# Attention and the MLP in one block: attention unrolled, the first MLP products between its last steps, w_in's chunks moved

## The edit

Attention and the later stages become one function, `program`, with one block: no barrier lies between them, and their SBUF and PSUM places are fixed by hand so that attention's buffers lie in room that the MLP uses later (w_out's halves, x2, g2, y_sb, table). Attention's 24 steps are written out on every engine; no loop over batches is left. The further edits:

- SyncE loads the values of step s-2 in step s throughout, and w_in's chunk s-5 in step s, in steps 5 to 20, through three buffers. ScalarE rounds chunk s-4 in step s, GpSimd splits it in its turn s, one chunk a step in 16 steps in a row.
- w_out's chunks 0 and 1, noise and the gate weights are issued after the last values; then the 18 blocks of zeros; then w_out's chunks 2 to 15.
- ScalarE splits x for tile 0 in steps 20 to 23 and rounds w_out's chunk 0 in step 23. VectorE takes the low parts in steps 21 to 23 and after the output of step 20.
- TensorE's first products of chunks 0, 1 and 2 stand between its last attention steps. VectorE's and ScalarE's work of chunks 0 and 1 is placed between attention's last copies.
- The second products of chunks 0 and 1 both follow the first product of chunk 3.
- The routing tables are prepared in chunk 8 of tile 0; the dummy cosine is gone; ScalarE waits for the zeros after tile 0.

```diff
+            for s in range(2, STEPS):
+                if s >= 3:
+                    sp.wait_ge(qkt_done, s - 2)
+                load_rows(sp, s, q, q_raw)
+                load_rows(sp, s, k, k_raw)
+                load_v(s - 2)
+                if 0 <= s - 5 < CHUNKS:
+                    load_w(s - 5)
...
+            load_v(STEPS - 2)
+            load_v(STEPS - 1)
+
+            sp.wait_ge(wlo_done, CHUNKS)
+            load_wo(0)
+            load_wo(1)
...
+            sp.wait_ge(zeroed, 3)
+            for n in range(NB):
+                sp.dma_start(out[n * P:(n + 1) * P, :], zero[:]).then_inc(out_zero, 16)
+            for f in range(2, FC):
+                load_wo(f)
```

TensorE:

```diff
+            for s in range(STEPS):
+                transpose_qk(s)
+                if s >= 1:
+                    scores(s - 1)
+                if s >= 3:
+                    transpose_prob(s - 3)
+                if s >= 4:
+                    weigh_values(s - 4)
+            scores(STEPS - 1)
+            transpose_prob(STEPS - 3)
+            weigh_values(STEPS - 4)
+            pe.wait_ge(wlo_done, CHUNKS)
+            pe.wait_ge(exp_done, STEPS - 1)
+            first(0, 0)
+            transpose_prob(STEPS - 2)
+            first(0, 1)
+            weigh_values(STEPS - 3)
+            transpose_prob(STEPS - 1)
+            weigh_values(STEPS - 2)
+            first(0, 2)
+            weigh_values(STEPS - 1)
+
             tile(0)
```

ScalarE:

```diff
+            for s in range(STEPS):
+                copy_q(s)
+                if s >= 2:
+                    exps(s - 2, 1)
+                if 0 <= s - 4 < CHUNKS:
+                    round_w(s - 4)
+                if s == STEPS - DC:
+                    act.wait_ge(o_evac, NT)
+                if s >= STEPS - DC:
+                    split_x(0, (s - STEPS + DC,))
+                if s == STEPS - 1:
+                    round_wo(0)
+                if s >= 1:
+                    exps(s - 1, 0)
+            exps(STEPS - 2, 1)
+            exps(STEPS - 1, 0)
+            exps(STEPS - 1, 1)
+
+            turn(0, 0)
+            act.wait_ge(cst, 32)
+            round_wo(1)
             tile(0)
+            act.wait_ge(out_zero, 16 * NB)
```

VectorE, after its 24 steps (each: `copy_k`, `most`, `copy_prob`, `over_sums`, `copy_o`, and in steps 21 to 23 one `split_x`):

```diff
+            most(STEPS - 1)
+            copy_prob(STEPS - 3)
+            over_sums(STEPS - 2)
+            copy_o(STEPS - 4)
+            split_x(0, (DC - 1,))
+            over_sums(STEPS - 1)
+            whole(0, 0)
+            coarse(0, 0)
+            copy_prob(STEPS - 2)
+            fine(0, 0)
+            copy_o(STEPS - 3)
+            gates(0, 0)
+            copy_prob(STEPS - 1)
+            whole(0, 1)
+            coarse(0, 1)
+            fine(0, 1)
+            copy_o(STEPS - 2)
+            gates(0, 1)
+            copy_o(STEPS - 1)
             tile(0)
```

More of the change, by code:

```diff
@@ L138, in build @@
         idx_x = sb("idx_x", [P, 1], I32)
[L139 to L145, removed]
@@ L497, in split_product @@
+        program(nc, q, k, v, w_in, w_out, w_gate, w_noise, noise, w1, w2, const, at, ident, small, bfc, sm, xT,
+                wgt, [a - 4 * WE for a in w_end], raw, ybuf, table, slotw, gidx, sidx, plan, x_row, idx_x, out)
 def split_product(nc, psum, stationary, moving, start, stop):
@@ new lines, in first @@
+            def first(i, f):
+                if not (isinstance(i, int) and i == 0) or f >= 2:
+                    pe.wait_ge(g_done, FC * i + f - 1)
+                for d in range(DC):
+                    if f == 0:
+                        pe.wait_ge(xlo_done, DC * i + d + 1)
+                    x = split_product(nc, psH[:, f % 2, 0:TT], [w[:, d, f * P:(f + 1) * P] for w in win],
+                                      [x[:, d, :] for x in x2], d == 0, d == DC - 1)
+                x.then_inc(h_done, 1)
+                return x
@@ L770, in tile @@
                         second(i, f - 2)
-                    elif not first and f == 0:
+                    elif f == 0:
                         second(i - 1, FC - 1)
@@ L776, in tile @@
                         transpose_x(0)
-                    if not first:
+                    if not start:
                         route(i - 1, f)
@@ new lines, in whole, with coarse @@
+            def whole(i, f):
+                m = FC * i + f
+                dve.wait_ge(turns_done, m + 1)
+                nc.vector.tensor_scalar(turns, turns, ROUND, -ROUND, ALU.add, ALU.add).then_inc(whole_done, 1)
+            def coarse(i, f):
+                m = FC * i + f
+                dve.wait_ge(whole_done, m + 1)
+                nc.vector.scalar_tensor_tensor(out=angle[:], in0=turns, scalar=-C1, in1=psH[:, f % 2, 0:TT],
+                                               op0=ALU.mult, op1=ALU.add).then_inc(part_done, 1)
@@ new lines, in fine, with gates @@
+            def fine(i, f):
+                m = FC * i + f
+                dve.wait_ge(part_done, m + 1)
+                nc.vector.scalar_tensor_tensor(out=angle[:], in0=turns, scalar=-C2, in1=angle[:],
+                                               op0=ALU.mult, op1=ALU.add).then_inc(angle_done, 1)
+            def gates(i, f):
+                m = FC * i + f
+                dve.wait_ge(cos_done, m + 1)
+                if not (isinstance(i, int) and i == 0) or f >= 2:
+                    dve.wait_ge(glo_done, m - 1)
+                nc.vector.tensor_tensor(gate[:, f % 2, :], psH[:, f % 2, 0:TT], angle[:], ALU.mult
+                                        ).then_inc(g_done, 1)
@@ L1219, in tile @@
                         copy_y(i - 1)
-                    dve.wait_ge(cos_done, m + 1)
-                    if not first or f >= 2:
-                        dve.wait_ge(glo_done, m - 1)
-                    nc.vector.tensor_tensor(gate[:, f % 2, :], h, angle[:], ALU.mult).then_inc(g_done, 1)
+                    gates(i, f)
                     if f == FC - 1 and not last:
@@ new lines, in _ @@
+            nc.vector.memset(wgn[:], 0.0).then_inc(wg_zero, 1)
+            dve.wait_ge(ident_in, 16)
+            nc.vector.tensor_copy(identb[:], ident[:]).then_inc(cast, 1)
+            for s in range(STEPS):
+                copy_k(s)
+                if s == 0:
+                    cast_mask()
+                if s >= 1:
+                    most(s - 1)
+                if s >= 3:
+                    copy_prob(s - 3)
+                if s >= 2:
+                    over_sums(s - 2)
+                if s >= 4:
+                    copy_o(s - 4)
+                if s == 14:
+                    dve.wait_ge(cst, 32)
+                    nc.vector.tensor_copy(bfc[:], bf_raw[:, 0:2 * P])
+                if s > STEPS - DC:
+                    split_x(0, (s - STEPS + DC - 1,))
@@ L1433, in tile @@
                 for f in range(FC):
+                    if first and f == 0:
+                        pool.wait_ge(s_done, STEPS)
+                    if first and f == 2:
+                        pool.wait_ge(pv_done, STEPS)
                     if first:
```

656 lines of the change are left out of this document (279 added, 377 removed).

## The computation

```python
# attention: batch 4, 8 heads, 576 positions, head size 64
scores = scale * np.matmul(q, k.transpose(0, 1, 3, 2))      # scale = 1 / 8
# heads 0-3: 0 <= rel < 32; heads 4-7: 0 <= rel < 128 and rel % 4 == 0
scores = np.where(masks[None], scores, -1000000000.0)
attn = np.exp(scores - np.max(scores, axis=-1, keepdims=True))
attn = attn / (np.sum(attn, axis=-1, keepdims=True) + 1e-09)
attn_out = np.matmul(attn, v)
x = attn_out.transpose(0, 2, 1, 3).reshape(2304, 512)
# MLP
h = x @ w_in                       # 512 -> 2048
y = (h * np.cos(h)) @ w_out        # 2048 -> 512
# top 2 of 8 experts, each 512 -> 1024 -> 512
noisy = y @ w_gate + np.log1p(np.exp(y @ w_noise)) * noise
top2, top2_w = best two and their softmax
out[mask] += top2_w * (np.maximum(y[mask] @ w1[e], 0) @ w2[e])
```

## Baseline

| what | value |
|---|---|
| median of 3 runs | 1078.42 us |
| profiled execution, its own time | 1079.32 us |
| its span | 1077.5 us |
| TensorE busy | 1037.3 us, 96% |
| VectorE, ScalarE, GpSimd busy | 588.0, 472.5, 372.2 us |
| last k transposes of attention start | 107.74 us |
| first MLP product starts | 127.98 us |

### Its profile

How to read it: one execution, slowest core, us unless ns; L and a number is a source line. 1 busy time by engine, 2 the same in 40 slices (tenths; PEclk the granted TensorE clock), 3 DMA queues, 4 the chain that set the end, 5 groups by cost and what they waited for, 6 DMA issues and landing times. The chain is left out here.

```text
span 1077.5 us, 21125 instructions
## 1 busy us (share of the span) xinstructions
PE 1037.3 (96%) x5935; PEld 889.5 (83%) x5936; DVE 588.0 (55%) x1181; ACT 472.5 (44%) x1069; POOL 372.2 (35%) x403
## 2 busy tenths in 40 slices
PE   6889799999999999999999999999999999999997
PEld 5677689889989989889888778888888888888885
DVE  4778665667587586686786753333333423434222
ACT  5788454454354534534547324333333323333221
POOL 3556466312122222222232333333243333335322
PEclk9999899999999999999999999999999999999999
DMA  8777622100000000005006254334332343311212
GB/s 196 169 183 191 212 69 60 40 0 1 29 0 0 29 0 29 0 0 186 1 11 225 89 183 145 136 97 168 115 136 99 136 149 136 139 64 58 64 59 64
DMA packets 99280, 98.75 MB, mean 92 GB/s; under 512 B 70221, under 2 KB 70701, under 8 KB 99248
## 3 DMA queue, kind: packets, MB, share of 16 engines
q1 hardware_dynamic: 87872, 67.01, 20.9%
q0 software_dynamic: 9760, 30.94, 8.2%
q10 hardware_dynamic: 1616, 0.39, 0.2%
HBM read 79.44 MB, written 19.92 MB: 92 GB/s over the span
## 5 line engine op out<-in xcount | busy, mean ns | idle before, releaser
L1443 POOL TENSOR_TENSOR g_lo<-gate,g_hi 128x384 fp32r<-128x384 f32 x95 | 97.5, 1027 | 300.8 <-ACT g_hi L967 300.8
L500 PE MATMUL psH<-x_hi,w_lo 128*128 128x384 f32 x384 | 133.5, 348 | 4.8 <-DVE x_lo L1152 2.4
L500 PE MATMUL psY<-w_hi,h_lo 128*128 (+1 forms) x320 | 129.5, 405 | 3.0 <-DVE h_lo L1269 1.7
L1009 ACT ACTIVATE h_hi<-psY 128x512 fp32r<-128x512 f32 x80 | 43.5, 596 | 202.0 <-PE psY L830 202.0
L501 PE MATMUL psH<-x_lo,w_hi 128*128 128x384 f32 x384 | 130.1, 339 | 0.0
L500 PE MATMUL psH<-w_hi,xe_lo 128*128 (+1 forms) x320 | 129.5, 405 | 0.5 <-DVE w_lo L1249 0.5
L502 PE MATMUL psH<-x_hi,w_hi 128*128 128x384 f32 x384 | 129.8, 338 | 0.0
L502 PE MATMUL psY<-w_hi,h_hi 128*128 (+1 forms) x320 | 125.7, 393 | 0.0
L502 PE MATMUL psH<-w_hi,xe_hi 128*128 (+1 forms) x320 | 125.5, 392 | 0.0
L1280 DVE SCALAR_TENSOR_TENSOR res<-psY,table,acc 128x512 f32<-128x512 f32 x37 | 27.8, 751 | 178.0 <-DMA acc<-out,early_i 91.2
L501 PE MATMUL psY<-w_lo,h_hi 128*128 (+1 forms) x320 | 124.7, 390 | 0.0
(11 more groups left out here) (202 smaller groups left out, 2059.5 us busy)
## 6 DMA issues: line engine op xcount, KB each, us to landing
xT<-in_w SPq DMA_DIRECT2D x32, 1024.0 KB, 5.3
out<-zero SPq DMA_DIRECT2D x18, 256.0 KB, 3.7
y_rows<-y_sb SPq DMA_DIRECT2D x6, 768.0 KB, 3.5
w_raw<-in_w_in SPq DMA_DIRECT2D x16, 256.0 KB, 3.7
y_sb<-in_w_out SPq DMA_DIRECT2D x16, 256.0 KB, 2.6
q_raw<-in_q SPq DMA_DIRECT2D x40, 96.0 KB, 2.7
v_raw<-in_v SPq DMA_DIRECT2D x28, 128.0 KB, 2.8
k_raw<-in_k SPq DMA_DIRECT2D x37, 96.0 KB, 2.8
```

The lines of the kernel that those rows point to most:

```text
L500: nc.tensor.matmul(psum, s_lo, m_hi, start=start, stop=False)
L1009: nc.scalar.activation(h2[0][:, 4 * i:4 * i + 4, :], eT[:, 4 * i:4 * i + 4, :], ACT.Copy).then_inc(h_hi, 1)
L1443: nc.gpsimd.tensor_tensor(g2[1][:, f % 2, :], gate[:, f % 2, :], g2[0][:, f % 2, :], ALU.subtract).then_inc(glo_done, 1)
```

## On the chip

Run time went down by 0.5%.

| | before | after |
|---|---|---|
| median of 6 runs (range), us | 1079.72 (1078.14 to 1083.68) | 1074.05 (1073.2 to 1077.22) |
| ratio to before, 95% interval | | 0.995 (0.9929 to 0.997) |
| profiled execution / its span, us | 1079.32 / 1077.5 | 1074.26 / 1072.5 |
| T(23), start of attention's last step | 107.74 | 108.31 |
| chunk 4's first product, tile 0 | 144.71 | 139.10 |

The account below looks back on a forecast made before the run. TensorE, busy 96%, was taken as the bound, with gain only before about 145 us. Attention 0, seam -9.9 and w_out wait +1.0 gave -8.9, say -9.0: 1069.4 us median, own range 1066.5 to 1073, with rivals 1062.5 to 1077.

Parts of the forecast that it names:

- x_lo, of which three quarters are made in steps 21 to 23: Seam: VectorE makes x_lo inside its 0.77 us wait for the scores, about 0.5 us each; last quarter ready at 118.0.
- The walk of the seam: From T(23) to chunk 4's first product, traced with before's times: chunk 4 starts at 134.8 instead of 144.71, -9.9 us.
- Attention at 0, between -1.2 and +1.5: Attention up to T(23): queue gains against instruction fetches and later w_in chunks; middle taken, 0 us.
- ScalarE's wait for w_out's chunk 0, +1.0: Step 23: the chunk lands near T(23)+5.3, wanted at +2.95, making gate 0 about 1 us late; 0 to +2.4.
- The zeros at no cost: Zero writes ahead of w_out's chunk 2: it is split by 128.2, wanted at 136.9, cover 8.7 us.
- fetching hidden: Rival, 22%: SyncE's lead absorbs held issues in attention, steps run at their compute cycle; total -15.0, 1063.4 us.
- clock stays at 1.2 GHz: Rival, 12%: the clock falls in the seam nevertheless, chunks 1 to 3 take 3.84 us each; 1075.5 us.
- Slower: Rival, 10%: instruction blocks bound attention, a loss from 2.3 us per block on; 1080.5 us at 2.5.
- given back in the first tile: Rival, 6%: w_out's chunks, queued behind the zeros, come over 8.7 us later than counted; 1077 and about no change.

Follow-up runs that it names:

- The seam undone: Kernel after, but TensorE's first products of chunks 0 to 2 and VectorE's work of chunks 0 and 1 moved behind attention; 1079.76 us, ratio 0.9998.
- The two repairs of x_lo: Two separate edits of the kernel after: x_lo moved to GpSimd behind its normalising (1070.12 us), or kept on VectorE ahead of the sums (1071.73 us).
- TensorE's loop: Kernel after with TensorE's attention steps 6 to 23 as a hardware loop, three passes of six steps, other engines unrolled; 1071.63 us, ratio 0.9931.
- w first: Kernel after with w_in's chunk s-5 issued by SyncE as the first transfer of step s, not the last; 1071.66 us, ratio 0.993.
- all three repairs: Kernel after with w_in's chunk issued first, x_lo on GpSimd and TensorE's steps looped, together; 1068.05 us, ratio 0.9886.
- the last kernel: The kernel with all three repairs, plus chunk 0's second product moved ahead of the last weighing of values; 1065.44 us, ratio 0.9864.
- x_lo on GpSimd: Kernel after with tile 0's low parts of x taken by GpSimd behind its normalising, not by VectorE; 1070.12 us, ratio 0.9909.
- x_lo before the sums: Kernel after with x_lo kept on VectorE but placed ahead of the sums that release GpSimd's normalising; 1071.73 us, ratio 0.9929.
- the last two kernels: The kernel with all three repairs (1068.05 us), and the same with chunk 0's second product ahead of the last weighing of values (1065.44 us).

## Review

### Why the prediction was right, and where it was off

- **Direction and place: right; size: short.** Faster, and the gain in the seam alone. The seam undone (ratio 0.9998) shows that without the interleaved products nothing of it is left. The median fell by 5.67 us where 9.0 were forecast, and 1074.05 lies outside the forecast's own range of 1066.5 to 1073; it lies inside 1062.5 to 1077, which was widened for the rivals.
- **The step that was mis-sized: "x_lo, of which three quarters are made in steps 21 to 23, about 0.5 us each, inside VectorE's 0.77 us wait for the scores".** It measured 1.91 us, because it ran beside GpSimd's normalisation. Three times 1.36 us too much before the seam's first product pushed the next row maximum and the next normalisation, and a wait grew to 1.85 us, after which the clock fell to 1.2 GHz; the fourth, at 120.16, held the sums of step 23. With that step repaired in two ways the seam is 28.0 and 28.9 us. The trace of before held what was needed: GpSimd's normalisation starts at 112.66 right behind the sums, and x_lo was placed behind the same sums. I gave x_lo the wait in time, and did not ask what the neighbour engine does in it. The Trainium skill (SBUF — State Buffer, Who interferes with whom) states the rule: a VectorE instruction with two SBUF inputs and a GpSimd instruction that reads SBUF share a read interface, and the second to start is fully blocked until the first is done. All four x_lo agree (1.91 beside GpSimd, 0.55 when moved ahead of it), and so do the two copies out of PSUM at 115.12, which began beside the same normalisation and took 0.48 us together.
- **The walk of the seam: 3.7 us short, 1.0 of it hidden by luck.** The forecast of 28.1 was the walk's 27.1 and the 1.0 for w_out, which didn't come (below); the seam took 30.8. The two repairs of x_lo give back 2.8 and 1.9 of the 3.7. The seam is 2.7 of the 4.0 us by which the profiled execution missed the forecast; the rest is 0.6 before T(23) and 0.6 from chunk 4 on.
- **Attention at 0, between -1.2 and +1.5: right (+0.57), by the parts named.** That it came so near has luck in it: 0 was taken as the middle of two bounds, 0.45 of the 0.57 is a later start, and T(23) moves by about 1 us between profiles. Eight blocks came (8.2 forecast), though 10 us apart and not 12; the issues behind one take 0.9 to 1.5 us longer (1.35 forecast); w_in's chunk is late, which I priced by its last place alone, while it cost ScalarE a wait in eleven steps. TensorE's loop halved the blocks and w first took away the wait for w_in, and T(23) came 2.4 to 3.4 (0.8 to 0.9 of it by an earlier start) and 0.7 to 1.8 us earlier. Which of the two limits a given step isn't told apart: they share the queue, and each repair alone made the other show.
- **ScalarE's wait for w_out's chunk 0, +1.0: wrong, 0.** The sum let k(23) be issued 2.7 us before T(23), as before, though the part on attention had just found that it would be 5.35; it was 5.36 (102.95). So the chunk was issued 1.15 us ahead of T(23) (107.16) and not about 1.4 behind it, and landed at most 3.9 us later, by 111.1. ScalarE, itself held up by the late row maximum, came to it at 112.32 and shows no idle time there. The copy of step 22's output did hold the last values (1.34 us at 131.98), as the walk said.
- **The zeros at no cost: right.** The writes began at 112.86 and took 11.61 us, w_out's chunk 2 was issued at 125.74, and from chunk 4 on nothing was lost but 0.6 us.
- **The rival "fetching hidden"** had T(23) at 103; it was 108.31. By the Trainium skill (Runtime: NRT & Kernel Launch, Instruction fetch mechanics) crossing a block is mostly hidden and unrolling is preferred. For TensorE's own supply the trace agrees; for the other transfers it doesn't, and with TensorE looped the kernel was not slower. With all three repairs T(23) was 103.77, and 103.97 in the last kernel, where TensorE shows no wait for k and the last six steps take 4.28 each: near the rival's number, so what kept the kernel after from it was in the main the queue.
- **The rival "clock stays at 1.2 GHz"** half came: it was at 0.50 from 118 to 121 instead of to the seam's end, after a wait of 1.85 where I had counted 1.4. Where the same place waited 0.93 (x_lo on GpSimd) and 1.37 (x_lo before the sums) it stayed at 1.00.
- **Slower, or given back in the first tile:** neither. The blocks cost about what I took (0.9 to 1.5 us each), and not the 2.3 us from which the change would have lost.

What stays open: the medians of w first, of TensorE's loop and of x_lo before the sums lie within 1 us of the kernel after, with ranges that overlap, while their profiled executions stand 2.7 to 3.5 us lower. Part of that gap is the slow execution that was profiled of the kernel after. Their mechanisms are shown by the traces, the sizes of each alone only roughly; that the last two kernels are faster than the kernel after is clear by time too.

### What to carry to other kernels

- When work is put into another engine's wait, look at what the neighbours do in that very stretch: here an instruction with two SBUF inputs on VectorE, placed right behind what releases GpSimd, took as long as GpSimd's did (1.91 and 1.89 us). The same instruction ahead of that release took 0.55.
- In a stage whose transfer queue has no lead, count its issues and the blocks of code fetched beside it as one resource: here looping TensorE gave room, and reordering mostly chose who was late. Removing the barrier gained nothing measurable in this kernel without other work in the waits behind it.

### What the runs showed of the hardware

- x_lo (128 x 384, two SBUF inputs) on VectorE: 0.55 us alone, 1.91 when started 0.4 us into GpSimd's 1.89 us operation, 1.55 and 1.73 when started 0.8 and 0.6 us into it, ending 0.4 us after that one each time. On GpSimd it takes 1.00.
- Behind each 16 KB instruction block among the transfers SyncE's next issues took 0.9 to 1.5 us longer, though a block's own share of the DMA engines' time is under 0.1% of the stretch. Four blocks fewer, by TensorE's loop, gave 1.5 to 2.5 us from T(0) to T(23).
- The granted clock fell to 0.50 in all five profiles in which TensorE waits 1.79 to 1.86 us in the seam (in four of them after the wait, in one just before its end), and stayed at 1.00 where the same place waited 0.93 and 1.37.
